# Wider identity products, 22 unread products and another order of the last scatters in an attention and mixture-of-experts kernel

## The edit

Three things are changed. In `early_slots` a product with the identity covers 256 columns instead of 128 where the bank has them (the additional columns of `wide` are zeros, so they add nothing). Between the placing of rows (`late_rows`) and the branch to expert 0, 22 products of 256 columns go to a bank that nobody reads. And GpSimd scatters the last expert's tiles in the order 2, 1, 0 instead of 2, 0, 1.

```diff
+    WARM_INPUT = 22
...
-                for j in (2, 0, 1):
+                for j in (2, 1, 0) if e == E - 1 else (2, 0, 1):
...
                 for j in range(SLT):
-                    own = slice(j * P, (j + 1) * P)
+                    own = slice(j * P, min((j + 2) * P, CAP))
                     if j == 0:
                         pe.matmul(dst[:, 0:CAP], slots_hi[:, j, cols], wide[:, :], start=True, stop=False)
                     else:
-                        pe.matmul(dst[:, own], slots_hi[:, j, cols], wide[:, 0:P], start=False, stop=False)
-                    pe.matmul(dst[:, own], slots_lo[:, j, cols], wide[:, 0:P], start=False, stop=False)
+                        pe.matmul(dst[:, own], slots_hi[:, j, cols], wide[:, 0:own.stop - own.start],
+                                  start=False, stop=False)
+                    pe.matmul(dst[:, own], slots_lo[:, j, cols], wide[:, 0:own.stop - own.start],
+                              start=False, stop=False)
+
+            def keep_warm_input():
+                pe.wait_ge(*low_done(U0))
+                pe.wait_ge(s_g, STEPS)
+                for _ in range(WARM_INPUT):
+                    pe.matmul(h_bank[0][:, 0:2 * P], w_hi[0][:, 0:P], w_hi[0][:, 0:2 * P], start=True, stop=True)
...
                 if n == 1:
                     announced = announce(0)
+            keep_warm_input()
             go_on(0, announced, "first", (f"expert0_{WIDTHS[0]}", WIDTHS[0]))
```

## The computation

```python
def _moe_ref(x, w_in, w_out):
    h = x @ w_in
    g = h * (1.0 / (1.0 + np.exp(-1.702 * h)))
    return g @ w_out

def _moe2_ref(x, w_gate, w1, w2, capacity):
    logits = x @ w_gate
    expert_idx = np.argmax(logits, axis=1)
    # gate_w = softmax(logits)[expert_idx]
    for i in range(N):
        e = expert_idx[i]
        if counts[e] < capacity:
            disp[e, counts[e]] = x[i]; pos[i] = counts[e]
            counts[e] += 1; keep[i] = True
    h = np.maximum(np.einsum('ecd,edf->ecf', disp, w1), 0.0)
    y = np.einsum('ecf,efd->ecd', h, w2)
    # out[i] = gate_w[i] * y[expert_idx[i], pos[i]] where keep[i], else 0
```

## The kernel as it stood

| | |
|---|---|
| time, median of 3 (lowest, highest) | 539.32 us (538.16, 539.39) |
| the profiled execution's own time | 539.55 us |
| its span | 537.7 us |
| TensorE busy | 514.4 us, 96% of the span |
| VectorE, ScalarE, GpSimd busy | 283.5, 226.5, 184.6 us |
| mean granted TensorE clock | 0.984 |
| chain that ended last | PE 84%, DVE 6%, issue 3%, POOL 3% |

### One profiled run, no edit

One profiled execution on the slowest core, in us unless ns is written; L12 is line 12 of the kernel. 1 busy time (PEld: TensorE's weight loads), 2 busy tenths in 40 slices (PEclk: granted clock), 3 DMA queues, 4 the chain that ended last, 5 costly groups with the idle time before them and its releaser, 6 DMA issues.

```text
span 537.7 us, 8909 instructions
## 1 busy us (share of the span) xinstructions
PE 514.4 (96%) x3366; PEld 431.9 (80%) x3366; DVE 283.5 (53%) x548; ACT 226.5 (42%) x381; POOL 184.6 (34%) x209
## 2 busy tenths in 40 slices
PE   7979999999999999999999999889999999999992
PEld 7768888888888888888888887788998878888881
DVE  4986664544233342323556446834455477747850
ACT  2553555434132222213443344325655366756620
POOL 4863533000000003000000300215667488988941
PEclk9999999999999999999999999889999999999997
DMA  8975332498000002001222652156865478766100
GB/s 276 282 244 165 133 108 108 158 294 254 1 0 1 1 1 79 1 0 40 78 79 81 209 175 79 60 161 200 311 232 177 136 282 302 273 218 217 43 26 32
DMA packets 26412, 74.21 MB, mean 138 GB/s; under 512 B 5488, under 2 KB 5616, under 8 KB 26353
## 3 DMA queue, kind: packets, MB, share of 16 engines
q1 hardware_dynamic: 22080, 66.78, 37.9%
q0 software_dynamic: 3840, 6.32, 3.3%
q10 hardware_dynamic: 432, 0.33, 0.2%
HBM read 60.78 MB, written 18.91 MB: 148 GB/s over the span
## 4 chain that ended last, share of the span: by engine, by line
PE 84%; DVE 6%; issue 3%; POOL 3%; DMA 1%; ACT 1%; POOLq 0%; DVEq 0%; ACTq 0%
PE bank L1175 11%; PE bank L1177 11%; PE bank L1176 11%; PE bank L1221 8%; PE bank L1223 8%; PE bank L1222 8%; PE bank L1188 4%; PE bank L1421 3%; PE bank L1423 3%; PE bank L1422 3%; PE bank L1419 2%; PE bank L1190 2%; POOL w_lo L345 2%; PE bank L1167 2%; PE bank L1133 1%
## 5 line engine op out<-in xcount | busy, mean ns | idle before, releaser
L345 POOL TENSOR_TENSOR w_lo<-raw,w_hi 128x256 fp32r<-128x256 f32 x100 | 85.8, 893 | 36.1 <-ACT w_hi L329 36.1
L598 ACT ACTIVATE g<-bank 128x512 f32<-128x512 f32 x48 | 28.6, 597 | 135.5 <-PE bank L1177 135.5
L522 POOL DMA_INDIRECT dispatched_rows<-rows,slot_idx x12 | 12.4, 1035 | 209.8 <-issue 114.5
L830 DVE SCALAR_TENSOR_TENSOR g<-g,bank 128x512 f32<-128x512 f32 x48 | 32.9, 686 | 96.8 <-ACT g L598 96.8
L329 ACT ACTIVATE w_hi<-raw 128x1024 fp32r<-128x1024 f32 x80 | 82.8, 1053 | 2.3 <-DMA raw<-dense_units 2.3
L1175 PE MATMUL bank<-x_hi,w_hi 128*128 128x512 f32 x192 | 77.8, 405 | 1.4 <-DVE x_lo L823 1.4
L1221 PE MATMUL bank<-w_hi,g_hi 128*128 128x512 f32 x192 | 77.1, 401 | 0.0
L1223 PE MATMUL bank<-w_hi,g_lo 128*128 128x512 f32 x192 | 76.0, 396 | 0.0
L1222 PE MATMUL bank<-w_lo,g_hi 128*128 128x512 f32 x192 | 75.9, 395 | 0.0
L1177 PE MATMUL bank<-x_hi,w_lo 128*128 128x512 f32 x192 | 75.7, 394 | 0.0
L1176 PE MATMUL bank<-x_lo,w_hi 128*128 128x512 f32 x192 | 75.5, 393 | 0.0
(11 more groups left out here) (137 smaller groups left out, 947.8 us busy)
## 6 DMA issues: line engine op xcount, KB each, us to landing
raw<-expert_units SPq DMA_DIRECT2D x64, 512.0 KB, 5.5
raw<-dense_units SPq DMA_DIRECT2D x16, 512.0 KB, 5.4
tile_in<-attention_tiles SPq DMA_DIRECT2D x12, 592.0 KB, 7.0
dispatched_rows<-empty SPq DMA_DIRECT2D x24, 257.0 KB, 13.2
slot_rows<-dispatched_rows SPq DMA_DIRECT2D x24, 257.0 KB, 4.2
tile_in<-attention_tiles SPq DMA_DIRECT2D x12, 384.0 KB, 4.9
out<-rows,e_token POOLq DMA_INDIRECT x24, 4.8
mask<-masks ACTq DMA_DIRECT2D x1, 288.0 KB, 4.8
```

The costliest lines, as they stand in the source:

```text
L345: last = engine.tensor_tensor(w_lo[u % RING][:, part], raw[u % RING][:, part], w_hi[u % RING][:, part].bitcast(F32), ALU.subtract)
L830: dve.scalar_tensor_tensor(g32[i % 2][:, :], g32[i % 2][:, :], 1.0, h_of(i)[:, :], ALU.add, ALU.mult).then_inc(s_g, 1)
```

## On the chip

The edit hardly moved the run time (-0.35%).

The changed kernel takes 537.42 us (median of 22 executions, lowest 536.18), the kernel before 539.41 us (median of 22, 536.58 to 542.10). The ratio is 0.9965 with a 95% interval of 0.9950 to 0.9981: 1.9 us less, between 1.0 and 2.7. One of the 22 executions of the changed kernel took 1289.98 us; it is counted as slow and left out of the ratio, and the highest of the others took 539.61. Single executions of one kernel lie up to 6 us apart, more than any part of this change is worth, so much of what follows goes by stages of the traces and not by whole times. The profiled execution took 536.58 us, with a span of 534.7 us against 537.7 before.

A forecast was written before the change was run, and what follows sets the result against it. The prediction took TensorE to bound the kernel around the first edit. Its terms, 0.5 + 0.95 + 1.27 = 2.7 us, led from 539.3 to 536.6 us, with a range of 535.0 to 538.3.

The forecast's parts named there:

- the order of the last scatters: At the kernel's end: tile 1's scatter goes first, inside GpSimd's idle time, so the last issue ends 1.27 us sooner.
- The clock term: Ahead of expert 0: 22 unread products keep the clock, saving 1.7 us, and delay expert 0 about 0.75 us; net 0.95.
- The shift should survive: After expert 0: TensorE's later waits are short, so the time gained there should last; no size of its own.
- The widening: Identity products before the placing: nearly the same spacing at double width; two chances in five of holding the clock, worth 0.5 us.
- the fall of the clock at the placing: Clock at 0.50 from about 346.4 to 349.9: nine placing products cost 0.32 us instead of 0.17, some 1.3 us.

## Afterwards

### Why the prediction was right, and where its terms were not

The prediction was 536.6 us, a gain of 2.7 us made of three terms. Measured were 537.42 us and a gain of 1.9 us (interval 1.0 to 2.7): the direction and the range held, the sum was too large by two of its terms.

**The main cause is the order of the last scatters.** I expected 1.27 us: tile 1's scatter goes into the time in which GpSimd waits for tile 0, so that one scatter and not two stand between tile 0's rows and the end. It brought 1.17 us. In the three traces with the old order the end, from the start of tile 0's rows, takes 9.90 or 9.91 us, in the five with the new one 8.73 or 8.74, whatever else is in the kernel. With the 22 unread products taken out of the change, and the new order left in, the kernel still was faster than before (538.48 against 539.69 us, ratio 0.9972, 0.9949 to 0.9994).

**The clock term, net 0.95 us, had the right mechanism and missed two costs.** I reasoned that the 22 unread products would fill TensorE's idle time ahead of expert 0, keep the clock from falling, return 1.7 us and hold expert 0 back by 0.75 us. The first half holds: expert 0's hidden products took 7.39 to 7.43 us in the three kernels with products of 256 columns, at a granted clock of 1.00, and 8.96 to 8.98 us in the four without, at 0.81: 1.55 us. With the 22 products cut to 8 columns they took 10.24 us: TensorE was busy 2.5 of 3.2 us with these, and the clock still fell to its 1.2 GHz level. Nor does this rest on single traces only: over all timed executions the mean granted clock was 0.991 to 0.993 in the three kernels that held it at expert 0 and 0.987 to 0.990 in the other five.

Of the cost I took the wrong reason, that the products take longer than the idle time. The kernel before starts expert 0 1.93 us after the placing, and with the 22 products it was 2.94 and 3.00 us. But the widening without any unread products took 2.88 us, the change without them 3.01, and with only 12, which end after 1.6 us, it was 3.50 us, of which 1.9 us are issue. Only the two kernels with neither the widening nor unread products start expert 0 early (1.93 and 1.85 us). In all eight traces the start comes, by an estimate, 2.5 to 3.1 us after the landing of an instruction transfer, while its distance from the placing runs from 1.85 to 3.50 us. So the late start looks like one of the code's arrival, and not of TensorE's work. This is argued from the traces: no run moved that transfer alone, and whether the widening and the products move it or chance does stays open. Against the mean of the four kernels without the products (2.42 us) they cost 0.55 us.

**"The shift should survive" is the step that failed.** I read that later waits of TensorE are short and took the gain as passing through. The fifth expert's first product waits, by way of `e_in` and a row buffer that ScalarE must write, for a scatter of the expert before to land. It waited 0.88, 1.00, 1.17 and 1.40 us in the four traces without unread products (mean 1.11) and 1.50, 1.64, 1.85 and 2.01 us in the four with them (mean 1.75): 0.64 us given back. It isn't that TensorE arrives early at something that runs at its own pace: the scatter is issued 90.9 to 91.0 us after expert 0's outputs begin in all eight traces, and only its landing takes longer, 6.9 to 7.4 us instead of 6.3 to 6.8.

The traces show what stands in its way. Ahead of the scatter SyncE issues three transfers of rows and then eight of weights. In the four kernels with unread products the three take 2.94 to 3.26 us to issue instead of 1.28 to 2.34, and the weights begin 82.7 to 83.0 us after the start of expert 0's outputs instead of 81.0 to 82.1. From 94 to 97 us after that start, while the scatter has still to land, the DMA engines are then busy at 1.01 to 1.03, against 0.58 to 0.78 in the other four. Within those four, too, the busiest goes with the longest wait (0.78 and 1.40 us). I take it that the scatter queues behind weights that come later. No run changed these transfers alone, so this is argued. What makes the three slower is open; an instruction transfer that starts 80.5 to 81 us after the outputs took 1.58 to 1.84 us in the kernels with unread products and 0.95 to 1.12 in those without. In two of the four traces with the longer wait, at waits of 2.01 and 1.85 us, the clock fell right behind it. From expert 0's outputs to tile 0's rows, the wait taken off, these two took 163.5 us against 162.0 in the other six: 1.5 us more.

Together, for 22 wide products: 1.55 us returned, less 0.55 at expert 0's start, less 0.7 at the fifth expert (2.01 and 1.64 against 1.11), leaves about 0.3 us, and the chance of another fall stands against it. That is a mean. By the stages the products are worth 0.9 us in the changed kernel against the change without them (they cost nothing at the start there, 2.94 against 3.01 us), and -0.5 us, before the fall, when put alone into the kernel before. The times leave it open: with the products alone the ratio was 0.9997 (0.9973 to 1.0020), which holds zero and the 0.95 us too.

**The widening, taken at 0.5 us as two chances in five of 1.3, brought nothing that can be seen.** Alone, it gave 1.0010 (0.9981 to 1.0040). That it would cost nothing where it stands was right: the stretch from the first identity product to the first placing product is 4.43 to 4.45 us in all eight traces, the identity products stand 0.11 to 0.12 us apart at either width, and 22 unread products of 8 columns took 2.51 us where 22 of 256 took 2.79. The Trainium skill, on the page "TensorE: Matmul & The Clock Gate", section "LDWEIGHTS (loading the stationary operand)", puts a load of 128 columns of weights at 128/1.2, that is 107 ns. By that rule products of 8, 128 and 256 columns of this kind should all start about that far apart, and the traces agree. But the fall of the clock at the placing, which I priced from the one trace of before, is in none of the other seven, two of which have the narrow identity products and no fall. I took one execution's clock for the kernel's. The same page of the Trainium skill says, in the section "What's actually happening", that the window by which the clock is decided is "free-running — it doesn't reset when your kernel starts"; that fits a fall which one execution shows and another doesn't, while the fall at expert 0 is in all five traces without wide unread products.

The terms as measured, 1.17 + 0.3 + 0, give 1.5 us, and the interval of the measured gain, 1.0 to 2.7, holds that. The range was met by the scatters' term and by its own width: of the 2.7 us forecast, 1.45 stood on the other two terms, which brought about 0.3.

### What to carry to other kernels

Issue last what becomes ready last: a transfer that is ready early and queued behind the late one costs nearly its whole issue time at the end (1.17 of 1.27 us here), and putting it right is a gain that shows in every trace alike. For products that only keep TensorE's clock, the count and the busy time don't tell enough: here 22 of 8 columns didn't keep it and 12 of 256 did. What they return has to be followed to the end of the kernel, since here 1.55 us at one stage shrank to about 0.3 us by a later start and a longer wait 100 us on. Where executions differ by more than the part in question, compare stages of several traces, and price no fall of the clock from a single one.

### What the runs showed of the hardware that I had not expected

- 22 products of 8 columns with a load of 128 columns of weights each took 2.51 us, with 256 columns 2.79 us. The narrow ones left the granted clock to fall to 0.50, the wide ones held it; 12 wide ones in 1.6 us, followed by 1.9 us of idle time, held it as well.
- The start of a branch's target body varies with the same instructions ahead of it: TensorE's first product of expert 0 came 0.6 us after the last part of `e_in` was written in two kernels and 1.6 us after it in one that differs from them by the width of some products. In all eight traces it came 2.5 to 3.1 us after the landing of an instruction transfer.
- 22 or 12 additional products ahead of expert 0 went with a scatter that lands 0.6 us later, 90 us further on, with three transfers ahead of it that took 2.94 to 3.26 us to issue instead of 1.28 to 2.34, and with DMA engines busy at 1.01 to 1.03 instead of 0.58 to 0.78 as it lands, though the engines' instructions around them had kept their distances.
